# Running products of gates: half of the batches formed on GpSimd beside VectorE

### What is the reference?

```python
mag = np.sqrt(a_re * a_re + a_im * a_im)
scale = np.minimum(mag, 0.999) / (mag + 1e-06)
a_re_n, a_im_n = (a_re * scale, a_im * scale)
for t in range(S):
    new_re = ar * S_re - ai * S_im
    new_im = ar * S_im + ai * S_re
    S_re, S_im = (new_re + kv, new_im)
    y[:, :, t] = np.einsum('bhd,bhde->bhe', q[:, :, t], S_re)
...
out[mask] = gate_w[mask, None] * (h @ w2[e])      # experts, 3072 tokens of 384
h = a * b @ w3                                    # last network
return (h @ w_out)
```

### What does the change do?

The running products of batches 0 and 1 stay on VectorE, with half as many columns in each operation. Those of batches 2 and 3 are formed by the same 63 steps on GpSimd, with scratch space in a part of `rows0` that is filled late. VectorE waits for them ahead of the join of a late batch, ScalarE ahead of the copy that overwrites the scratch space. The stores of the folded weights are issued from the SP queue instead of GpSimd's.

```diff
-        prods = L.rows0[:, :, :].rearrange("p c v -> p (c v)")[:, 0:4 * NG * BLK].rearrange(
+        early_prods = L.rows0[:, :, :].rearrange("p c v -> p (c v)")[:, 0:8 * 2 * GB * NCH].rearrange(
             "p (w c n h) -> p w c n h", w=2, c=2, h=2)
+        prods = [early_prods[:, w] for w in range(2)]
...
+        PRODS_IN_ROWS0 = 3
+        LATE = [(2, 4)]
+
+        def prefix(ops, eng, prods, b, end, step, done):
+
+            at = gates[:, :, b * GB:end * GB].rearrange("p x g (c j h) -> p x (g c) j h", j=SUB + 1, h=2)
+            cols = (end - b) * GB * NCH
+            for u in range(SUB - 1):
+                re, im = (at[:, x:x + 1, :, u].broadcast_to([P, 2, cols, 2]) for x in (RE, IM))
+                if done + u:
+                    eng.wait_ge(step, done + 2 * u)
+                ops.tensor_tensor(prods[0], at[:, :, :, u + 1], re, ALU.mult)
+                ops.tensor_tensor(prods[1], at[:, :, :, u + 1], im, ALU.mult).then_inc(step, 1)
+                eng.wait_ge(step, done + 2 * u + 1)
+                ops.tensor_tensor(at[:, RE, :, u + 1], prods[0][:, 0], prods[1][:, 1], ALU.subtract)
+                ops.tensor_tensor(at[:, IM, :, u + 1], prods[0][:, 1], prods[1][:, 0], ALU.add).then_inc(step, 1)
+
+        def late_prods(b, end):
+
+            tiles = L.rows(0 if b <= PRODS_IN_ROWS0 else 1)[:, NCH - 2:NCH, VC:VC + 4 * (end - b) * GB * NCH]
+            return [tiles[:, w].rearrange("p (c n h) -> p c n h", c=2, h=2) for w in range(2)]
+
+        def late_ready(b):
+
+            return 2 * (SUB - 1) * next(i + 1 for i, (first, end) in enumerate(LATE) if first <= b < end)
...
             sp.wait_ge(gates_scaled, B)
             load_k(0)
             load_q(0)
+            for f in range(KF):
+                sp.wait_ge(lw_ready, 2 * f + 2)
+                sp.dma_start(io["lw_hi"][:, f], L.early_hi[:, f % 2].bitcast(F32)).then_inc(lw_stored[f % 2], DMA)
+                sp.dma_start(io["lw_lo"][:, f], L.early_lo[:, f % 2].bitcast(F32)).then_inc(lw_stored[f % 2], DMA)
...
                 act.wait_ge(y_psum, g + 1)
+                if b < 2 and m == NU - 1 and c == NCH - 2:
+                    act.wait_ge(late_prefix, late_ready(B - 1 if b else PRODS_IN_ROWS0))
...
-            for f in range(KF):
-                pool.wait_ge(lw_ready, 2 * f + 2)
-                pool.dma_start(io["lw_hi"][:, f], L.early_hi[:, f % 2].bitcast(F32)).then_inc(lw_stored[f % 2], DMA)
-                pool.dma_start(io["lw_lo"][:, f], L.early_lo[:, f % 2].bitcast(F32)).then_inc(lw_stored[f % 2], DMA)
+            for b, end in LATE:
+                pool.wait_ge(gates_scaled, end)
+                if b > PRODS_IN_ROWS0:
+                    for m in range(NU):
+                        pool.wait_ge(qs_in[m], DMA * n_qs)
+                prefix(nc.gpsimd, pool, late_prods(b, end), b, end, late_prefix, late_ready(b) - 2 * (SUB - 1))
+            pool.wait_ge(late_prefix, late_ready(B - 1))
...
-            at = gates[:, :, :, :].rearrange("p x g (c j h) -> p x (g c) j h", j=SUB + 1, h=2)
-            for u in range(SUB - 1):
-                re, im = (at[:, x:x + 1, :, u].broadcast_to([P, 2, NG * NCH, 2]) for x in (RE, IM))
-                if u:
-                    dve.wait_ge(prefix_step, u)
-                nc.vector.tensor_tensor(prods[:, 0], at[:, :, :, u + 1], re, ALU.mult)
-                nc.vector.tensor_tensor(prods[:, 1], at[:, :, :, u + 1], im, ALU.mult).then_inc(products, 1)
-                dve.wait_ge(products, u + 1)
-                nc.vector.tensor_tensor(at[:, RE, :, u + 1], prods[:, 0, 0], prods[:, 1, 1], ALU.subtract)
-                nc.vector.tensor_tensor(at[:, IM, :, u + 1], prods[:, 0, 1], prods[:, 1, 0],
-                                        ALU.add).then_inc(prefix_step, 1)
-            dve.wait_ge(prefix_step, SUB - 1)
+            prefix(nc.vector, dve, prods, 0, LATE[0][0], prefix_step, 0)
+            dve.wait_ge(prefix_step, 2 * (SUB - 1))
...
+                if step == 0 and k % 2 == 0 and b >= LATE[0][0]:
+                    dve.wait_ge(late_prefix, late_ready(b))
```

More of the change, by code:

```diff
@@ L663, in attention @@
         delta_ready, gates_scaled = sem("delta_ready"), sem("gates_scaled")
-        products, prefix_step = sem("products"), sem("prefix_step")
+        prefix_step, late_prefix = sem("prefix_step"), sem("late_prefix")
         halves_done, joined = sem("halves_done"), sem("joined")
```

### What did one profiled run look like?

One profiled execution on the slowest core, in us unless ns is written; L12 is line 12 of the kernel. 1 busy time (PEld: TensorE's weight loads), 2 busy tenths in 40 slices (PEclk: granted clock), 3 DMA queues, 4 the chain that ended last, 5 costly groups with the idle time before them and its releaser, 6 DMA issues.

```text
span 915.3 us, 11775 instructions
## 1 busy us (share of the span) xinstructions
PE 768.5 (84%) x4541; PEld 642.2 (70%) x4541; DVE 496.5 (54%) x963; ACT 331.9 (36%) x657; POOL 128.5 (14%) x127
## 2 busy tenths in 40 slices
PE   0039800399999999899999999999999999999995
PEld 0025400188888888787888888888989898988885
DVE  4999999999999975766454454341111111212010
ACT  6931200354545434535452452333122222223120
POOL 0201100000000031310000000013222222323231
PEclk9999955599999999999999999999999999999998
DMA  9972120456666668127433430260000000000000
GB/s 381 388 258 98 55 83 0 122 147 176 188 173 167 188 168 264 71 76 246 142 100 106 125 107 12 73 208 1 35 0 35 1 27 9 18 18 9 26 1 35
DMA packets 46757, 99.19 MB, mean 108 GB/s; under 512 B 11617, under 2 KB 29921, under 8 KB 44385
## 3 DMA queue, kind: packets, MB, share of 16 engines
q1 hardware_dynamic: 41056, 79.37, 27.8%
q0 software_dynamic: 5632, 18.94, 5.7%
HBM read 60.32 MB, written 18.94 MB: 87 GB/s over the span
## 4 chain that ended last, share of the span: by engine, by line
PE 73%; DVE 18%; ACT 3%; DMA 2%; issue 2%; SPq 1%; POOL 0%; DVEq 0%
PE moe_bank L557 17%; PE moe_bank L559 17%; PE moe_bank L558 17%; PE bank L1346 4%; DVE rows L1056 3%; PE bank L1380 3%; DVE rows L1057 3%; PE bank L1396 2%; DVE gates L1059 2%; PE bank L1312 2%; DVE gates L1032 2%; DVE gates L1060 2%; PE bank L1400 1%; DMA gates<-a_im 1%; PE bank L1352 1%
## 5 line engine op out<-in xcount | busy, mean ns | idle before, releaser
L1933 DVE TENSOR_TENSOR u_sb<-x_in,moe_bank 128x512 f32<-128x512 f32 x48 | 33.0, 688 | 229.1 <-PE moe_bank L559 229.1
L1771 POOL TENSOR_TENSOR hid_lo<-u_sb,hid_hi 128x512 fp32r<-128x512 f32 x48 | 62.3, 1298 | 356.7 <-ACT hid_hi L1828 356.7
L557 PE MATMUL moe_bank<-xT_hi,w_hi 128*128 128x512 f32 x264 | 104.5, 396 | 0.0
L558 PE MATMUL moe_bank<-xT_lo,w_hi 128*128 128x512 f32 x264 | 104.3, 395 | 0.0
L559 PE MATMUL moe_bank<-xT_hi,w_lo 128*128 128x512 f32 x264 | 104.2, 395 | 0.0
L1325 PE MATMUL bank<-early_w_out,early_w3T 128*128 128x384 f32 x128 | 44.6, 505 | 63.2 <-DMA early_w_out<-w_out 59.7
L1325 PEld LDWEIGHTS bank<-early_w_out,early_w3T 128*128 128x128 f32 x128 | 24.5, 196 | 82.7 <-issue 61.1
L1847 ACT COPY x_in<-moe_bank 128x512 f32<-128x512 f32 x48 | 28.2, 587 | 143.6 <-PE moe_bank L559 143.6
L559 PE MATMUL moe_bank<-w_hi,hid_lo 128*128 128x384 f32 x192 | 64.4, 336 | 0.0
L558 PE MATMUL moe_bank<-w_lo,hid_hi 128*128 128x384 f32 x192 | 64.3, 335 | 0.0
L557 PE MATMUL moe_bank<-w_hi,hid_hi 128*128 128x384 f32 x192 | 64.3, 335 | 0.0
(11 more groups left out here) (219 smaller groups left out, 1643.6 us busy)
## 6 DMA issues: line engine op xcount, KB each, us to landing
stage<-w SPq DMA_DIRECT2D x10, 1536.0 KB, 7.7
ks<-mags SPq DMA_DIRECT2D x48, 144.0 KB, 2.8
x_sorted<-early_zero POOLq DMA_DIRECT2D x8, 772.0 KB, 19.7
qs<-gates SPq DMA_DIRECT2D x40, 146.2 KB
gates<-a_re SPq DMA_DIRECT2D x4, 1170.0 KB, 12.1
gates<-a_im SPq DMA_DIRECT2D x4, 1170.0 KB, 14.5
x_in<-x_sorted SPq DMA_DIRECT2D x24, 193.0 KB, 3.2
spare<-k SPq DMA_DIRECT2D x4, 1152.0 KB, 5.4
```

Source lines behind the costliest of these rows:

```text
L557: nc.tensor.matmul(out, l_hi, r_hi, start=first, stop=False)
L558: nc.tensor.matmul(out, l_hi, r_lo, start=False, stop=False)
L1771: nc.gpsimd.tensor_tensor(hid_lo[:, f], u_sb[:, f % 2], hid_hi[:, f].bitcast(F32), ALU.subtract).then_inc(u_lo_ready, 1)
L1933: nc.vector.tensor_tensor(u_sb[:, f % 2], a_sb[:, f % 2], bank_b[f % 2][:, :], ALU.mult).then_inc(u_ready, 1)
```

### What were the times without the change?

| what | value |
|---|---|
| time, median of 3 runs (lowest to highest) | 919.19 us (917.69 to 920.75) |
| profiled execution: its own time, its span | 917.07 us, 915.3 us |
| busy over the span: TensorE, VectorE, ScalarE, GpSimd | 768.5, 496.5, 331.9, 128.5 us |
| 64 to 154 us: TensorE, VectorE, ScalarE, GpSimd busy | 45.82, 85.65, 11.17, 8.59 us |
| 154 to 185 us: TensorE, VectorE, ScalarE, GpSimd busy | 10.14, 30.59, 9.09, 0.00 us |
| 185 to 230 us: TensorE, VectorE, ScalarE, GpSimd busy | 42.52, 43.43, 25.42, 0.00 us |

### Did it help?

The kernel now needs 2.1% more time.

The change made the kernel slower: 937.29 us (median, 936.39 to 939.54) against 917.83 us for the kernel before on the same chip, a ratio of 1.021 with a 95% interval of 1.020 to 1.023. The profiled execution took 938.74 us, its span is 936.9 us; before, these were 917.07 and 915.3 us.

What follows compares the result with a forecast made beforehand. The prediction took VectorE's running products to set the pace: 63 steps at 1.85 us make 117 us against 89.8, a loss of 27 us, so 919 + 27 = 946 us, 8 in 10 between 900 and 985.

Steps and rivals of the forecast that it cites:

- these products alone set the pace: From 63.88 to 153.66 us VectorE forms 63 steps of 1.43 us; gains or losses move the kernel's end one to one.
- half the columns: In VectorE's four operations a step: 144, 144, 72 and 72 elements fewer, so 0.43 us less; 63 steps give back 27 us.
- the engines do not seem independent: VectorE and GpSimd in the products: operations may take turns, as one at 840.66 us lasted 1.374 us where 0.682 is normal.
- 1.85 us a step: VectorE's step beside GpSimd: 63 steps take 117 us against 89.8, so 27 us are lost.
- bounds of 1.52 and 2.09 us: VectorE's step taking turns: GpSimd's 1.09 us plus 0.43 us of streaming, or with nothing of VectorE's 1.00 us hidden.
- lower bound of 1.09 us: GpSimd's step in the products: at least 0.36 us for 144 elements and 0.18 for 72, more by any fixed part.
- GpSimd would finish at about the same time as VectorE: End of the products: GpSimd done before the join of batch 2, 218.31 us before the change.
- the moved stores: Weight stores issued from another queue: claimed to change nothing on the path of the products.
- The way to the other side: In the products: blocking touches few short operations, step near 1.00 us, kernel about 892 us; chance of faster 0.22.

### Why the kernel became slower, and where the prediction was right

The main cause of the 19.5 us that the kernel became slower: the VectorE operations of the running products read both inputs from SBUF, and while a GpSimd operation that reads SBUF runs they have to wait. With the change the two engines' short operations alternate one by one, and VectorE is slowed to GpSimd's pace: its step of four operations takes 1.76 us where the same operations take 0.97 us with GpSimd idle and took 1.43 us at double width before the change. Over 63 steps that moves the joins (the work on VectorE that follows the products) from 153.66 to 174.68 us, 21.0 us, and the profiled executions differ by 21.7 us (917.07 and 938.74), the medians by 19.5 us.

The cause was isolated in both directions. With GpSimd only writing zeros to its scratch space, with the same waits and signals, VectorE's step was 0.97 us; with GpSimd copying, which reads SBUF, it was 1.22 us. With one of VectorE's product tiles in PSUM, the two operations that then read SBUF only once kept to 230 and 223 ns beside an unchanged GpSimd (469 and 536 ns in the changed kernel), while the two that read it twice were still held up, also the one that writes to PSUM. The Trainium skill, "SBUF — State Buffer", section "Who interferes with whom", says that a VectorE instruction with two SBUF inputs contends with a GpSimd instruction that reads SBUF, and not with one that only writes it; the runs agree on both halves, 1.22 us and 0.97 us a step.

The turns are not turns of whole operations. GpSimd's step alone (1.70 us) and VectorE's alone (0.97 us) add to 2.67 us, and the shared step is 1.76 us, so a good part of each VectorE operation runs while GpSimd works. Which part has to wait, no run shows.

Point by point:

- The prediction held that these products alone set the pace and that what they lose reaches the end of the kernel one to one. Right in the profiled executions: joins, first chunk and last chunk were late by 21.0, 21.2 and 20.6 us.
- It held that half the columns would take about 0.43 us off VectorE's step, leaving 1.00 us. Right for VectorE alone: with the engines one after the other the step was 0.97 us.
- It held that the engines do not seem independent and may take turns, from a single late operation in the trace before (1.374 us for 0.682, begun while GpSimd was busy). Right, and the main cause.
- It took 1.85 us a step, between bounds of 1.52 and 2.09 us, and so a loss of 27 us. The direction and the range held, the term was a little too large: the step was 1.76 us and the loss 21.0 us. That it came so near is in part luck, for two errors in it partly cancelled. GpSimd's own step went in at its lower bound of 1.09 us, scaled from 1.29 us at 512 elements with the fixed part left open; alone it is 1.70 us, for it takes 0.50 us for 144 elements and 0.31 for 72. These two give 0.19 us for 72 elements and so some 0.12 us fixed in each operation. On the other hand VectorE's part was added, 0.43 us at the least, and in fact the shared step is only 0.06 us longer than GpSimd's 1.70 alone. With 1.70 us in place of 1.09 the same sum would have given 2.13 to 2.67 us a step, a loss of 44 to 78 us. GpSimd's own time a step was the number to find.
- It held that GpSimd would finish at about the same time as VectorE, well before its result is used. Right: 175.9 and 174.7 us.
- It held that the moved stores change nothing on this path. Right: alone they gave 916.78 against 918.47 us.
- The way to the other side, 892 us with a step near 1.00 us, had the right step for an undisturbed VectorE. With GpSimd only writing (the late products left out), the joins began at 125.5 us, which is 28 us early; the disturbance is what stood against it.

Taking the disturbance off VectorE in half of its operations was not enough to win. With the tile in PSUM the joins came 9.8 us earlier than in the kernel before, and yet the kernel took 924.79 against 919.06 us. GpSimd's products then ran beside VectorE's long operations, ended at 225.3 us, and were waited for 7.25 us. Of the 9.8 us, 4.8 were gone before the chunk loop began: the same VectorE operations of the joins, back to back, took 36.9 us beside GpSimd and 32.1 us before, the first four of them 4.29 us for 3.56. Between the opening of the first and of the last chunk another 12.8 us were lost, 7.25 of them this wait; how the remaining 5.6 us divide was not isolated.

Left open: why, in the steady pattern, VectorE loses 0.78 us a step and GpSimd only 0.06. The rows show that each waiting VectorE operation ends soon after a GpSimd operation does and that the next GpSimd operation is never long in coming, but no run varied the order in which they start.

### What carries over to other kernels?

Before giving half of a chain of VectorE operations to GpSimd, count the SBUF inputs of each: where VectorE's have two and GpSimd's read SBUF, both are slowed, here to about the pace of the slower engine, and by these figures the split only pays if GpSimd's own step (here 1.70 us for half the columns) is shorter than VectorE's step for all of them (here 1.43 us). A smaller share for GpSimd was not run. Work that only writes (here zeros) went to GpSimd at no cost to VectorE, and a VectorE operand in PSUM took that operation out of the contest. Then look for what GpSimd will meet next, because VectorE's long operations hold it up too, and its result may come due.

### What did the runs show of the hardware?

- GpSimd's operations with two float32 inputs in 128 partitions take 0.31 us for 72 elements, 0.50 for 144 and 1.30 for 512; VectorE's take 0.23 and 0.30 us for the first two. The Trainium skill, "GPSIMD Engine Reference", section "Engine selection", puts GpSimd at about half of VectorE's speed for two inputs; by whole steps of 1.70 and 0.97 us it is a factor of 1.74 here.
- The blocking works the other way with long operations: GpSimd's 72 elements took 1.03 us behind a VectorE operation of 768, and in the run with a VectorE tile in PSUM its 144 elements took up to 3.04 us (0.50 is usual) and its 72 elements up to 4.00 us (0.31), across several VectorE operations in a row.
- A wait of this kind shows as duration of the instruction and not as idle time before it, so VectorE looked busier (517.5 for 496.5 us) with less to compute.
